# Token mixing as seven block products on staged weight halves, with the second batch's difference to the first formed on GpSimd

## The diff under test

The four mixes (2 batches x 2 output halves) with a sum over real and imaginary are a 2 x 2 by 2 x 2 block product. It is formed with seven products in place of eight (four of two each). GpSimd computes the seven weight blocks per token tile during the MLP (`stage_tok`), splits them and stores the halves to DRAM (`tok_parts`); during the products they are only loaded, into a ring of four. The operand blocks are z of batch 0 (P2, P1), the difference of the batches and further differences: `apart_of`, `across` and `back` on GpSimd, `turned` on VectorE, their high parts on ScalarE and low parts on VectorE. Sums of banks are kept in the home of x.

```diff
+            def store_tok(s):
+                sp.wait_ge(plain_ready, s + 1)
+                sp.dma_start(tok_parts[s, :, 0:PLAIN, :, :], tok_plain[:, :, :, :].bitcast(F32)).then_inc(plain_stored, 16)
+                if s + 2 < TILES:
+                    load_tok(s + 2)
+                sp.wait_ge(mixed_ready, s + 1)
+                sp.dma_start(tok_parts[s, :, PLAIN:PARTS, :, :], tok_mixed[:, :, :, :].bitcast(F32)).then_inc(mixed_stored, 16)
...
+            def stage_tok(s):
+                pool.wait_ge(tok_loaded[s % 2], 16 * (s // 2 + 1))
+                if s >= 1:
+                    pool.wait_ge(mixed_ready, s)
+                w = tok_sb[:, s % 2, :, :]
+                first, last = w[:, :, 0:CN], w[:, 1, CN:SEQ]
+                a11, a12, a21, a22 = w[:, 0, 0:CN], w[:, 1, 0:CN], w[:, 0, CN:SEQ], w[:, 1, CN:SEQ]
+                nc.gpsimd.tensor_tensor(tok_sum[:, 2, :], a11, a21, ALU.subtract)
+                step(nc.gpsimd.tensor_tensor(tok_sum[:, 0, :], a21, a22, ALU.add))
+                step(nc.gpsimd.tensor_tensor(tok_sum[:, 1, :], tok_sum[:, 0, :], a11, ALU.subtract))
+                step(nc.gpsimd.tensor_tensor(tok_sum[:, 3, :], a12, tok_sum[:, 1, :], ALU.subtract))
+                if s >= 1:
+                    pool.wait_ge(plain_stored, 16 * s)
+                high(tok_plain[:, 0:2, 0, :], first)
+                step(high(tok_plain[:, 2, 0, :], last))
+                low(tok_plain[:, 0:2, 1, :], first, tok_plain[:, 0:2, 0, :])
+                low(tok_plain[:, 2, 1, :], last, tok_plain[:, 2, 0, :]).then_inc(plain_ready, 1)
+                if s >= 1:
+                    pool.wait_ge(mixed_stored, 16 * s)
+                step(high(tok_mixed[:, :, 0, :], tok_sum[:, :, :]))
+                low(tok_mixed[:, :, 1, :], tok_sum[:, :, :], tok_mixed[:, :, 0, :]).then_inc(mixed_ready, 1)
...
+            split_quarter(EARLY_QUARTERS)
+            stage_tok(0)
+            stage_tok(1)
+            split_quarter(LAST)
+            stage_tok(2)
+            stage_tok(3)
+            pool.wait_ge(ch_mm, CT * CHUNKS * LATE)
+            pool.wait_ge(theta_loaded, 16)
+            step(high(wth[:, :, :], raw_theta))
+            low(wtl[:, :, :], raw_theta, wth[:, :, :]).then_inc(theta_split, 1)
+            stage_tok(4)
+            stage_tok(5)
...
+        PRODUCTS = [Product(1, 0, True, (0, 0), None), Product(0, 0, True, (0, 0), 0),
+                    Product(3, 1, True, (1, 1), None), Product(4, 0, False, (1, 0), None),
+                    Product(6, 1, False, (1, 0), 1), Product(5, 0, False, (1, 1), 2),
+                    Product(2, 0, False, (0, 1), 3)]
+        P2, P1, P5, P6, P3, P7, P4 = range(PARTS)
+        BLOCKS_OUT = [PRODUCTS[j].block for j in (P1, P3, P7, P4)]
+        ENDED_BY = [P1, P3, P7, P4]
...
+            def apart_of(s):
+                pool.wait_ge(z_ready, TILES + s + 1)
+                if s >= 2:
+                    pool.wait_ge(turned_ready, s - 1)
+                    pool.wait_ge(apart_split, s - 1)
+                nc.gpsimd.tensor_tensor(apart[:, s % 2, :], z_next[:, s, 0, :], z_hi[:, s, 0, :].bitcast(F32),
+                                        ALU.subtract).then_inc(apart_step, 1)
+                pool.wait_ge(apart_step, s + 1)
+                nc.gpsimd.tensor_tensor(apart[:, s % 2, :], apart[:, s % 2, :], z_lo[:, s, 0, :].bitcast(F32),
+                                        ALU.subtract).then_inc(apart_ready, 1)
+            def across(s):
+                pool.wait_ge(apart_ready, s + 1)
+                nc.gpsimd.tensor_tensor(z_next[:, s, 0, :], z_next[:, s, 1, :], z_next[:, s, 0, :],
+                                        ALU.subtract).then_inc(across_ready, 1)
+            def back(s):
+                pool.wait_ge(turned_split, s + 1)
+                nc.gpsimd.tensor_tensor(turned[:, s, :], z_hi[:, s, 1, :].bitcast(F32), turned[:, s, :],
+                                        ALU.subtract).then_inc(back_step, 1)
+                pool.wait_ge(back_step, s + 1)
+                nc.gpsimd.tensor_tensor(turned[:, s, :], turned[:, s, :], z_lo[:, s, 1, :].bitcast(F32),
+                                        ALU.add).then_inc(back_ready, 1)
+            for t in range(TT):
                 rotate(t)
...
+                if m == 0:
+                    dve.wait_ge(plain_stored, 16 * TILES)
+                    dve.wait_ge(mixed_stored, 16 * TILES)
...
+            if t - 3 >= TILES:
+                s = t - 3 - TILES
+                dve.wait_ge(apart_high, s + 1)
+                nc.vector.tensor_tensor(apart_l[:, s, :], apart[:, s % 2, :], apart_h[:, s, :].bitcast(F32),
+                                        ALU.subtract).then_inc(apart_split, 1)
+            if TILES <= t - 2 < TT:
+                s = t - 2 - TILES
+                dve.wait_ge(apart_ready, s + 1)
+                nc.vector.tensor_tensor(turned[:, s, :], z_next[:, s, 1, :], apart[:, s % 2, :],
+                                        ALU.subtract).then_inc(turned_ready, 1)
...
+            def add(j, between=None):
...
+                for d in range(DC):
+                    dve.wait_ge(y_mm, j * DC + d + 1)
+                    bank = mix_bank[PRODUCTS[j].bank][d]
+                    for i, n, home in home_pieces(block, d):
+                        to = home if end is None else columns(u_end[end % 2][:, d, :], i, n)
+                        last = nc.vector.tensor_tensor(to, columns(bank, i, n), home, ALU.add)
+                    last.then_inc(u_added, 1)
+                    if between and d >= 1:
+                        between(d - 1)
+                if between:
+                    between(DC - 1)
...
             def outputs(n):
                 for e in range(DC):
+                    dve.wait_ge(v_mm, n * DC + e + 1)
+                    u = u_end[n % 2][:, e, :]
+                    nc.vector.scalar_tensor_tensor(u, channel_bank(n)[e][:, 0:CN], 0.0, u, ALU.max,
+                                                   ALU.add).then_inc(out_ready, 1)
             for t in range(TILES + 1, TT + 3):
                 rotation_vector(dve, t)
+                if t == TT:
+                    add(P2)
+            add(P1)
+            lows(lambda s: z_lo[:, s, 0, :], lambda s: turned[:, s, :], lambda s: z_hi[:, s, 0, :],
+                 turned_high, turned_split)
             dve.wait_ge(ch_hi, 1)
             nc.vector.tensor_tensor(wcl[:, :, :], raw_ch, wch[:, :, :].bitcast(F32),
                                     ALU.subtract).then_inc(ch_split, 1)
+            lows(lambda s: zi_l[:, s, :], lambda s: z_next[:, s, 1, :], lambda s: zi_h[:, s, :], zi_high, zi_split)
+            for d in range(DC):
+                u_low(0, d)
+            add(P5)
+            lows(lambda s: apart_l[:, s, :], lambda s: z_next[:, s, 0, :], lambda s: apart_h[:, s, :],
+                 across_high, across_split)
+            add(P6)
+            lows(lambda s: z_lo[:, s, 1, :], lambda s: turned[:, s, :], lambda s: z_hi[:, s, 1, :],
+                 back_high, back_split)
+            add(P3)
+            for d in range(DC):
+                u_low(1, d)
+            outputs(0)
+            add(P7)
+            for d in range(DC):
+                u_low(2, d)
+            outputs(1)
+            add(P4, lambda d: u_low(3, d))
+            outputs(2)
+            outputs(3)
+        def channel_bank(n):
+            return mix_bank[0 if n == 3 else 1]
...
+            def product(j):
+                high, low, split = operand[j]
+                fresh = PRODUCTS[j].fresh
                 for s in range(TILES):
+                    k = j * TILES + s
+                    if j == P2:
                         rotation_tensor(pe, TILES + 1 + s)
+                    pe.wait_ge(part_loaded[k % RING], 16 * (k // RING + 1))
+                    pe.wait_ge(split, s + 1)
                     for d in range(DC):
                         ds = slice(d * P, (d + 1) * P)
+                        bank = mix_bank[PRODUCTS[j].bank][d][:, 0:CN]
+                        if s == 0:
+                            bank_free(j, d)
+                        for m, (zt, low_part) in enumerate(((high, 0), (high, 1), (low, 0))):
+                            last = nc.tensor.matmul(bank, zt(s)[:, ds], ring[k % RING][:, low_part, :],
+                                                    start=(fresh and s == 0 and m == 0),
+                                                    stop=(s == TILES - 1 and m == 2),
+                                                    skip_group_check=not fresh)
                         if s == TILES - 1:
                             last.then_inc(y_mm, 1)
                     if s < TILES - 1:
                         last.then_inc(ring_used, 1)
+            def bank_free(j, d):
+                if j == P2 and d < 2:
+                    pe.wait_ge(h_split, FC * CHUNKS * LATES)
+                elif j == P2:
+                    pe.wait_ge(ch_added, CT * CHUNKS * LATES - CT + d - 1)
```

(200 more changed lines are left out.)

127 lines of the change are left out of this document (67 added, 60 removed).

## The computation

```python
def _moe2_ref(x, w_theta, w_tok_r, w_tok_i, w_ch):      # x: 2 x 768 x 512
    theta = x @ w_theta
    zr = x * np.cos(theta)
    zi = x * np.sin(theta)
    yr = np.einsum('ts,bsd->btd', w_tok_r, zr)          # w_tok_r, w_tok_i: 768 x 768
    yi = np.einsum('ts,bsd->btd', w_tok_i, zi)
    u = x + yr + yi
    return u + np.maximum(u @ w_ch, 0.0)
```

## Where the time went without the edit

| | |
|---|---|
| time, median of 3 runs | 540.22 us (539.85 to 540.65) |
| span of the profiled execution | 539.2 us |
| TensorE matmuls busy | 529.1 us (98%), 3364 instructions |
| VectorE, ScalarE, GpSimd busy | 265.4, 168.5, 182.7 us |
| 380 to 400 us: TensorE, VectorE, ScalarE, GpSimd busy | 19.56, 15.32, 10.78, 16.19 us |
| 400 to 430 us: the same | 30.00, 18.25, 16.16, 26.20 us |
| 430 to 460 us: the same | 29.86, 23.77, 7.19, 26.22 us |
| GpSimd busy from 250 to 350 us | 9.20 us |
| first range operation of the rotation (`frac`, L1364) | starts at 344.7 us |
| splits of the weights of MLP quarters 2 and 3 on GpSimd | 218.6 to 250.0 us |

### Profiler output for the unedited kernel

How to read it: one execution, slowest core, us unless ns; L and a number is a source line. 1 busy time by engine, 2 the same in 40 slices (tenths; PEclk the granted TensorE clock), 3 DMA queues, 4 the chain that set the end, 5 groups by cost and what they waited for, 6 DMA issues and landing times.

```text
span 539.2 us, 8658 instructions
## 1 busy us (share of the span) xinstructions
PE 529.1 (98%) x3364; PEld 482.3 (89%) x3364; DVE 265.4 (49%) x672; ACT 168.5 (31%) x428; POOL 182.7 (34%) x161
## 2 busy tenths in 40 slices
PE   7989999999999999999999999999999999999997
PEld 6778898899888998999988999797899999999997
DVE  7655945557556553223222132275865668316054
ACT  4464544345443521111101111445555422000010
POOL 5494300000000000795000600033599798362500
PEclk9989999999999999999999999999999999999999
DMA  6844244032320000135000200000032123332202
GB/s 203 255 144 148 65 154 153 16 91 71 90 67 0 21 1 1 26 132 157 0 1 0 61 28 1 0 1 1 1 87 60 40 78 89 121 114 79 68 28 90
DMA packets 24809, 36.94 MB, mean 69 GB/s; under 512 B 2240, under 2 KB 17600, under 8 KB 24768
## 3 DMA queue, kind: packets, MB, share of 16 engines
q1 hardware_dynamic: 24768, 36.38, 21.8%
HBM read 33.23 MB, written 3.15 MB: 67 GB/s over the span
## 4 chain that ended last, share of the span: by engine, by line
PE 81%; POOL 10%; DVE 4%; issue 3%; ACT 1%; DMA 0%; POOLq 0%; DVEq 0%; ACTq 0%
PE bank L1540 12%; PE bank L1156 12%; PE bank L918 12%; PE bank L938 12%; PE bank L1174 11%; PE bank L1558 6%; POOL trig L1301 4%; PE bank L568 4%; PE bank L548 3%; PE bank L531 3%; POOL ring_l L1284 3%; PE bank L1392 3%; POOL ring_h L1281 2%; PE bank L502 1%; PE bank L850 1%
## 5 line engine op out<-in xcount | busy, mean ns | idle before, releaser
L918 PE MATMUL bank<-xnT,w1h 128*128 128x256 f32 x384 | 73.8, 291 | 1.8 <-DVE xnT L873 1.8
L1156 PE MATMUL bank<-xnT,w1h 128*128 128x384 f32 x256 | 65.2, 335 | 0.0
L1540 PE MATMUL bank<-ring_h,z_hi 128*128 128x384 f32 x192 | 64.9, 338 | 0.1
L918 PEld LDWEIGHTS bank<-xnT,w1h 128*128 128x128 f32 x384 | 60.3, 192 | 4.7 <-DVE xnT L873 2.0
L1540 PE MATMUL bank<-ring_h,z_lo 128*128 128x384 f32 x192 | 64.3, 335 | 0.0
L1540 PE MATMUL bank<-ring_l,z_hi 128*128 128x384 f32 x192 | 64.2, 334 | 0.0
L1301 POOL TENSOR_TENSOR trig<-x,trig 128x512 f32<-128x512 f32 x24 | 32.8, 1389 | 67.9 <-ACT trig L1348 67.9
L918 PE MATMUL bank<-xnT,w1l 128*128 128x256 f32 x192 | 54.4, 284 | 0.0
L842 POOL TENSOR_TENSOR rstd<-rtmp,minus_half 128x2 f32<-128x2 f32 x6 | 4.2, 697 | 143.2 <-DVE rtmp L813 143.2
L484 ACT ACTIVATE sp_buf<-sp_buf,row_max 128x256 f32<-128x256 f32 (+1 forms) x96 | 46.0, 481 | 19.6 <-DVE row_max L428 19.6
L1284 POOL TENSOR_TENSOR ring_l<-raw,ring_h 128x768 fp32r<-128x768 f32 x24 | 47.7, 1990 | 2.0
(11 more groups left out here) (128 smaller groups left out, 1111.0 us busy)
## 6 DMA issues: line engine op xcount, KB each, us to landing
raw<-wtokT SPq DMA_DIRECT2D x24, 384.0 KB, 3.3
raw<-w SPq DMA_DIRECT2D x8, 1024.0 KB, 6.5
v_sb<-vwin SPq DMA_DIRECT2D x16, 256.0 KB, 3.0
k_sb<-kcols SPq DMA_DIRECT2D x16, 200.0 KB, 3.6
q_sb<-qT SPq DMA_DIRECT2D x24, 128.0 KB, 3.1
outT<-out_sb SPq DMA_DIRECT2D x16, 192.0 KB, 1.9
v_sb<-vwin SPq DMA_DIRECT2D x8, 192.0 KB, 3.3
k_sb<-kcols SPq DMA_DIRECT2D x8, 136.0 KB, 3.5
```

Of the source, the lines that this page charges most:

```text
L918: last = nc.tensor.matmul(bank_of(n)[:, 0:AN], wt[q][:, d, f * P:(f + 1) * P], xnT[:, AT * c:AT * c + AT, low, d, :], start=(d, m) == orde ...
L1156: last = nc.tensor.matmul(h_bank[f % 2][:, 0:CN], wt[slot][:, d, fs], tokens(low, d), start=first, stop=(d == DC - 1 and wt is w1l))
L1540: last = nc.tensor.matmul(bank, zt[b][:, s, r, ds], wt[j % RING][:, r, :], start=(s == 0 and r == 0 and m == 0), stop=(s == TILES - 1 and ...
```

## On the chip

Slower: a run takes 2.1% more time than it did.

The changed kernel takes 551.71 us (median of 4 runs, 551.12 to 552.18) against 540.06 us for the kernel before (4 runs): ratio 1.0212, 95% interval 1.0198 to 1.0227. It is slower by 2.1%; the interval has its lower end just under 2%, and well above no change. The time lies outside the range that was given.

A forecast was written before the change was run, and what follows sets the result against it. TensorE was taken to set the end where the change acts: 540.2 less 12.5 us of matmuls, plus 7.5 not collected around the rotation, 3 of later wait and 1 for staging, about 539 us; predicted 538.8, range 532 to 547.

The forecast's parts named there:

- TensorE loses 12.5 us of work: Four mixes of 576 matmuls become seven products of 504; all 12.5 us leaves the stretch rotating the second batch.
- A step takes 5.8 us, set by GpSimd's 5.6 us: Second batch's rotation: 5.8 us per step expected, against about 5.2 us of TensorE work, because other engines set the stretch.
- GpSimd's part: Per rotation step GpSimd drops a 3.5 us weight split, keeps 2.72 us rotation, gains two 1.4 us differences: 5.6 us.
- A new operation costs 1.0 us on VectorE: Each of two new 512-wide VectorE operations per rotation step takes 1.0 us, by the 1964 ns of the 1024-wide one.
- A wait of 3 to 4 us before the second product: The first bank addition stands behind the turned difference, which waits for GpSimd: 3 to 4 us before the second product.
- About 3 us of wait later: Second product's end to first channel matmuls: VectorE's 41 to 43 us against TensorE's 37.4 us, about 3 us of wait.
- Staging costs about 1 us: GpSimd staging of about 14 us per tile ends near 350 us, first range operation at 344.7: about 1 us wait.
- the strongest way to slower: Stores hold staging at 17 us per tile, rotation starts 10 us late, time 547 us; slower overall was given 0.39.

## Afterwards

### Why the prediction was wrong

The forecast was 538.8 us with 532 to 547 us as the range and faster as the likelier side; the kernel took 551.7 us against 540.1 us.

**The main cause.** The kernel became slower because in the last steps of the second batch's rotation (from 398 us on) VectorE stands waiting inside the step for ScalarE, with its later work queued behind the wait, the bank additions that the second product needs among it. The low part of the new difference waits for its high part, which ScalarE makes behind the two sines of the same step, and the sines wait for VectorE's range operations of that step. Range operations, low part of the transposed x, ScalarE's copy of it, sines, high part, low part, turned difference and the next range operations are then one serial loop of 8.7 us, where a step took 7.4 us before (range operations at 401.18, 408.57 and 415.97 us). With the high part alone moved ahead of the sines the steps fell to 6.6 us and the kernel took 545.5 us, 6.2 us less; with only the first product's bank additions moved ahead of the low part and the turned difference it took 547.8 us, 3.9 us less. With both of these moves, the low part of the transposed x ahead of the range operations, and the third product's bank additions ahead of four low parts, it took 540.4 us: the whole slowdown was the order of work in two queues, VectorE's and ScalarE's.

**TensorE loses 12.5 us of work.** Right: 72 fewer matmuls, and 12.48 us per product where nothing waits, and they left the rotation stretch. TensorE's busy time fell by only 7.8 us (529.1 to 521.3), as matmuls ran slower from 410 to 440 us, where the granted clock was 0.83, 0.89 and 0.60 in the three stretches of 10 us.

**A step takes 5.8 us, set by GpSimd's 5.6 us.** This is the step that failed. It added up what each engine does in a step and took the largest sum. No sum was near 8.7 us: what set the step was latency through two engines in turn, with VectorE waiting up to 2.9 us in each step for the high part. The queues were in the diff and were read for GpSimd and the turned difference, not for this wait. TensorE finished the first product at 424.2 us, 3.9 us ahead of the end of the first mix before (428.1 us), and 0.8 us of that it had before this rotation began: of the 12.5 us, 9.4 were lost in the steps, where the forecast had 3.6 (six steps of 5.8 us for 5.2 us of matmuls). That the queues of VectorE, ScalarE and GpSimd are strict first in, first out is what the Trainium skill says in "PSUM — Partial Sum Buffer", section "Engine vs sequencer instructions"; the trace agrees, since the first bank additions stood behind the low part and the turned difference, while VectorE waited 2.3 us for ScalarE.

**GpSimd's part.** The 5.6 us forecast for its work in a step was right in size (5.6 to 6.0 us in the kernels with the high part and the transposed x's low part moved), but it did not set the step of the changed kernel. With the four moves the chain of waits runs through it from 401.7 to 420.2 us, with one wait of 1.4 us for the sines. With the low part of the difference's second operand left out of the changed kernel the step stayed at 8.7 us. In the kernel with the four moves the same omission shortened the step from 6.4 to 5.4 us and the time from 540.4 to 534.4 us. So 6.0 us of the expected gain, which these moves did not bring back, went to GpSimd's second operation for the difference: without it the second product started 4.6 us earlier, and most of the rest was the clock, granted at 1.00 in its first 10 us where it had been 0.83. The 5.4 us are again a loop through VectorE and ScalarE, which one of the four moves made: VectorE takes the low part of the transposed x ahead of the range operations, ScalarE makes the high part that it needs behind the sines, and the sines wait for the range operations. That move, on top of the high part ahead of the sines, gained nothing (546.1 against 545.5 us), and how the other three do without it was not tried.

**A new operation costs 1.0 us on VectorE.** Too low where it mattered: it was half of the 1024-wide time, an average over two states. The 512-wide low part takes 0.68 us with GpSimd idle and 1.78 us beside it; the turned difference, which in this kernel runs beside GpSimd's rotation, takes 1.78 us in the loop. The Trainium skill, "GPSIMD Engine Reference", section "Key points", says that GpSimd shares its SBUF interfaces with VectorE and that operations of VectorE with two SBUF inputs contend; this case's rows agree, at 676 against 1780 ns.

**A wait of 3 to 4 us before the second product.** Right that the bank additions stood behind the turned difference; but what held that back was not GpSimd. VectorE waited 2.3 us for ScalarE's high part, and the low part and the turned difference then took 1.3 and 1.7 us. TensorE, done with the first product at 424.2 us, waited 8.9 us for them, until 433.1 us. With only these additions moved ahead the second product started 4.6 us earlier; with all four moves the wait was 3.4 us.

**About 3 us of wait later.** The sum was right: VectorE's work there, 41 to 43 us in the forecast, came to 41.3 us, with the low parts at 1.4 to 1.8 us each in the first two sets and 0.68 us in the last two. From the start of the second product to the end it was 116.3 us against 111.1 us, 5.2 us more. Half of that is the clock: after the idle stretch of 8.9 us the granted clock was 0.60 of full speed from 430 to 440 us, and the first 63 matmuls of the second product took 13.49 us where 0.173 us each make 10.9. VectorE was busy without a break from 447 to 472 us, as forecast, but it kept TensorE waiting for only 1.3 us, before the fifth product, for the third one's bank additions behind four low parts, and 0.8 us before the channel matmuls. With these additions first the time fell by 1.5 us. The clock after a wait was no term of the sum.

**Staging costs about 1 us.** It cost nothing: 13.7 us per tile, near the 14 us estimated, but the six tiles ended at 337.1 us and not near 350 us, and the first range operation started at 343.9 us against 344.7 us. The stores, which the strongest way to slower was built on, held nothing up: GpSimd's operations followed each other without a wait. The upper end of the range rested on them and not on the order of waits, which is why it was too low.

Together, from the spans of the profiled executions: 12.5 us saved, 9.4 us lost in the steps, 8.9 us before the second product, 5.2 us behind its start, and 0.8 us gained before the rotation, 10.2 us more in all.

What stays open: whether the remaining distance from 534.4 us to the 527.6 us that TensorE's work alone would give (540.1 less 12.5) can be had with the computation complete; this was not tried.

### What to carry to other kernels

Before adding up engines, follow one operand of the new work through the in-order queues and ask, for every wait, whether its releaser stands behind something that waits for this queue in the same step; such a loop costs its whole latency per step (8.7 us here), and with the releaser made ahead of that work the step fell to 6.6 us. Ask it again of every move: taking the low part of the transposed x ahead of the range operations closed a new loop, of 5.4 us. When matmuls are taken out of a stretch in which other engines work beside TensorE, the gain ends at the next slowest loop there, so price each of them (here steps of 8.7, 6.6, 6.4 and 5.4 us, one after the other, for 5.2 us of matmuls). Work that frees a bank or an operand of the next matmul goes ahead of work that is only due later.

### What the runs showed of the hardware

- A VectorE subtraction of two 128x512 f32 operands from SBUF took 676 ns with GpSimd idle and 1780 ns beside a chain of GpSimd operations; the GpSimd operation beside it grew too, from 1.3 to 2.2 us in one case (at 395.6 us). With GpSimd idle and ScalarE busy the subtraction on VectorE took 0.68 us. Operations of VectorE with a PSUM operand hardly changed (0.69 us for `frac` from a bank throughout).
- One idle stretch of TensorE cost twice: 8.9 us of wait, and then 2.6 us for a second product at a granted clock of 0.60 of full speed from 430 to 440 us, a mean between the two levels of 2.4 and 1.2 GHz, which was back at 1.00 from 440 us on. A shorter one did the same inside the rotation: after 3.2 us of wait the twelve theta matmuls of one tile and its transposes took from 410.4 to 415.1 us, where those of the tile before took from 401.6 to 404.8 us, and the granted clock was 0.83 from 410 to 420 us.
- Stores and loads of 199 to 280 GB/s between 240 and 310 us left TensorE's busy time at 100% and VectorE's operations as they were (4.28 us in the 20 us from 240, before and after).
